# Attention, soft experts and a gated product: copies, splits of weights and sums of the two changes of stage, shared out in another way

**Trace summary.** The page is one execution under the profiler, slowest core; times in us unless marked ns, Lnnn a source line. Parts: engine busy times, 40 slices in busy tenths (PEclk is TensorE's granted clock), DMA queues, the critical chain, the costliest instruction groups (busy, mean ns, idle before and its releaser), DMA issues.

```text
span 1087.2 us, 19249 instructions
## 1 busy us (share of the span) xinstructions
PE 1075.3 (99%) x6746; PEld 968.2 (89%) x6746; DVE 708.1 (65%) x1505; ACT 419.8 (39%) x975; POOL 340.1 (31%) x447
## 2 busy tenths in 40 slices
PE   9999899999999999999999999999999999999999
PEld 7777889899898989989899898989989889899997
DVE  7778967566564656656566564656657677486682
ACT  6888607142341514325152341614324433132230
POOL 1455704032240412214041230403214274154420
PEclk9999999999999999999999999999999999999999
DMA  8752111111111111111112111111211102102002
GB/s 196 188 135 71 41 38 59 40 39 59 45 53 39 39 58 28 50 58 39 39 39 58 39 53 43 39 40 38 59 49 49 37 3 78 39 21 74 25 1 87
DMA packets 91702, 59.27 MB, mean 55 GB/s; under 512 B 32736, under 2 KB 78048, under 8 KB 91648
## 3 DMA queue, kind: packets, MB, share of 16 engines
q1 hardware_dynamic: 90448, 58.27, 18.9%
q10 hardware_dynamic: 1200, 0.30, 0.1%
HBM read 56.15 MB, written 2.40 MB: 54 GB/s over the span
## 4 chain that ended last, share of the span: by engine, by line
PE 94%; DVE 2%; SPq 1%; issue 1%; POOL 1%; DMA 0%; ACT 0%; DVEq 0%
PE bank L1872 14%; PE bank L1873 14%; PE bank L1874 14%; PE bank L1747 14%; PE bank L1749 14%; PE bank L1748 14%; PE bank L1732 2%; PE bank L1695 2%; PE bank L1626 1%; DVE kept_c L1245 1%; SPq L502 0%; PE bank L1584 0%; PE bank L1666 0%; DMA nat<-in_k 0%; PE bank L1769 0%
## 5 line engine op out<-in xcount | busy, mean ns | idle before, releaser
L1872 PE MATMUL bank<-w2h,hh 128*128 128x512 f32 x680 | 266.9, 392 | 2.1 <-DVE w2l L1302 2.1
L693 POOL TENSOR_TENSOR hl<-kept_c,hh 128x320 fp32r<-128x320 f32 (+1 forms) x128 | 104.6, 818 | 523.7 <-ACT kept_c L892 523.7
L1873 PE MATMUL bank<-w2l,hh 128*128 128x512 f32 x680 | 265.5, 390 | 0.0
L1874 PE MATMUL bank<-w2h,hl 128*128 128x512 f32 x680 | 265.4, 390 | 0.0
L1414 DVE SCALAR_TENSOR_TENSOR acc<-bank,P,acc 128x512 f32<-128x512 f32 x135 | 101.4, 751 | 195.5 <-PE bank L1874 195.5
L1747 PE MATMUL bank<-xh,w1h 128*128 128x320 f32 (+1 forms) x704 | 210.0, 298 | 3.4 <-DVE kept_c L1245 3.2
L1245 DVE TENSOR_TENSOR kept_c<-bank,kept_c 128x256 f32<-128x256 f32 (+1 forms) x440 | 183.8, 453 | 38.0 <-PE bank L1749 34.6
L1749 PE MATMUL bank<-xh,w1l 128*128 128x320 f32 (+1 forms) x704 | 208.3, 296 | 0.0
L1748 PE MATMUL bank<-xl,w1h 128*128 128x320 f32 (+1 forms) x704 | 208.3, 296 | 0.0
L890 ACT ACTIVATE hh<-kept_c 128x256 fp32r<-128x256 f32 (+1 forms) x256 | 113.2, 443 | 155.3 <-DVE kept_c L1245 155.3
L791 ACT ACTIVATE kept_one<-bank 128x256 f32<-128x256 f32 (+1 forms) x88 | 34.7, 394 | 347.0 <-PE bank L1749 347.0
(11 more groups left out here) (155 smaller groups left out, 1418.1 us busy)
## 6 DMA issues: line engine op xcount, KB each, us to landing
raw<-in_moe_w SPq DMA_DIRECT2D x32, 512.0 KB, 3.6
raw<-in_moe_w SPq DMA_DIRECT2D x32, 256.0 KB, 2.8
raw<-in_moe_w SPq DMA_DIRECT2D x64, 128.0 KB, 2.7
bias<-cum_dram SPq DMA_DIRECT2D x14, 256.0 KB, 3.6
raw<-in_moe_w_a SPq DMA_DIRECT2D x12, 256.0 KB, 2.8
raw<-in_moe_w_b SPq DMA_DIRECT2D x24, 128.0 KB, 2.9
raw<-in_moe_w_out SPq DMA_DIRECT2D x6, 512.0 KB, 3.7
bias_tail<-cum_dram SPq DMA_DIRECT2D x16, 144.0 KB, 4.1
```

The lines of the kernel that those rows point to most:

```text
L693: pool.tensor_tensor(hl[:, 3 - place, columns(b, s)], src[:, 0:width(s)], hh[:, place, columns(b, s)].bitcast(F32), ALU.subtract).then_inc ...
L1872: pe.matmul(bank, hh[:, place, at], w2h[:, place, :], start=(nth == 0), stop=False)
L1873: pe.matmul(bank, hh[:, place, at], w2l[:, place, :], start=False, stop=False)
L1874: ins = pe.matmul(bank, hl[:, 3 - place, at], w2h[:, place, :], start=False, stop=(nth == 3))
```

**Starting point.**

| what | value |
|---|---|
| time, median of 3 runs | 1087.24 us (1087.05 to 1088.56) |
| the profiled execution: time, span | 1089.04 us, 1087.2 us |
| TensorE busy (matmul; weight load) | 1075.3 us, 99%; 968.2 us |
| VectorE, ScalarE, GpSimd busy | 708.1, 419.8, 340.1 us |
| stretch 118 to 124 us: TensorE, VectorE, GpSimd busy | 5.72, 5.86, 5.92 of 6 us |
| stretch 124 to 130 us: the same | 5.82, 5.13, 6.00 of 6 us |
| stretch 130 to 136 us: the same, granted clock | 3.74, 5.80, 4.31 of 6 us, 0.94 |
| stretch 136 to 150 us: the same, granted clock | 14.00, 8.41, 1.83 of 14 us, 0.90 |
| stretch 872 to 878 us: the same, granted clock | 5.06, 5.43, 3.44 of 6 us, 1.00 |
| stretch 878 to 884 us: the same, granted clock | 4.37, 2.76, 6.00 of 6 us, 1.00 |
| VectorE in a round of the gate (as at 157.26 us): copy to acc; idle; from one copy to the next | 0.68 us; 0.40 us; 2.99 us |
| VectorE's two splits of w1 for unit 3 (163.42 and 164.28 us) | 0.95, 1.22 us |

**Task.**

```python
# attention, for each of 2 x 8 heads
s_pos = np.maximum(s, 0.0); cum = np.cumsum(s_pos, axis=-1)
scores = scale * (q @ k^T) + np.minimum(-(cum_i - cum_j), 0.0)      # causal
attn = softmax(scores);  x = attn @ v                               # -> (1152, 512)
# experts, all of them for all tokens
P = np.exp(x @ w_gate - max)
for _ in range(8):
    P /= P.sum(1, keepdims=True) + 1e-09
    P /= P.sum(0, keepdims=True) + 1e-09
    P *= N / E
for e in range(E):
    out += P[:, e:e + 1] * (np.maximum(x @ w1[e], 0.0) @ w2[e])
# gated product
a = out @ w_a;  b = out @ w_b
return (a * b) @ w_out
```

**Patch.** In the first half, ScalarE copies the tiles of results into acc (new `keep_tile`, with a semaphore `acc_copied` of its own) where VectorE did; both weight units of the next half are rounded by ScalarE between those copies and split by VectorE between the tiles of results, as in all other halves, where unit 2 was rounded and split within the sets (its low parts on GpSimd) and unit 3 behind the last tile on VectorE. GpSimd's mixes of units 2 and 3 stand in sets 2 and 3 in place of set 0 and behind set 3. The four parts of w2 are rounded and split two and two in sets 1 and 2, in place of one, two and one in sets 1 to 3. At the passage, VectorE takes the last tile's two sums that don't read the bank (`sum_x2`) behind three more additions of the first set; GpSimd takes both products of the first set ahead of the last tile's low parts; TensorE waits for these low parts at product 6 in place of product 1. In the attention stage, w1's first two units are loaded one period later, and w_gate too. The counts of `acc_done` are lower by one half.

```diff
...
@@ -372,7 +373,7 @@
     W2_WITH = {0: (0, 1), 1: (2,), 2: (3,)}
-    W2_FIRST = {1: (0,), 2: (1, 2), 3: (3,)}
+    W2_FIRST = {1: (0, 1), 2: (2, 3)}
     def hidden_nth(i, half, b):
@@ -569,9 +570,9 @@
         for p in range(PAIRS):
             if p + 2 < PAIRS:
                 load_qk(p + 2)
-            if p in (0, 2):
+            if p in (1, 3):
                 load_unit(p // 2, p // 2, w1f[0, :, :, 0, p // 2, :], w1f[0, :, :, 1, p // 2, :])
-            if p == 1:
+            if p == 2:
                 sp.dma_start(wgf[:, :, :], w_gate.rearrange("(c p) e -> p c e", p=PART)).then_inc(gate_loaded, DMA)
             if p + 2 < PAIRS:
                 load_bias(p + 2)
...
@@ -724,16 +725,15 @@
             for n in range(4):
                 m, s = divmod(n, 2)
                 nth = 4 * h + n
+                if first and n == 3:
+                    mix(3, 1, 2)
                 if not (first and n < 2):
                     low_hidden(8 * e + nth, nth, 2 * h + m, s, 0)
                 if first and n == 2:
-                    low_w1(2, 0, 0)
-                    low_w1(2, 0, 1)
+                    mix(2, 0, 2)
                 low_hidden(8 * e + nth, nth, 2 * h + m, s, 1)
-                if n % 2 == 0 and not (first and n == 2):
+                if n % 2 == 0 and not first:
                     mix(4 * e + 2 * h + 2 + m, m, 2 * e + h + 2)
-            if first:
-                mix(3, 1, 2)
         half_of_sets(0, 0)
         half_of_sets(0, 1)
@@ -777,9 +777,9 @@
             for n, (m, s) in enumerate(ab_sets(g)):
                 j = len(AB_SETS) * g + n
                 multiply(j, n, s, 0)
+                multiply(j, n, s, 1)
                 if j == 0:
                     low_x2_sums(NT - 1)
-                multiply(j, n, s, 1)
                 if n < 2:
                     mix_ab(g, 2 + n)
                 if n in (5, 7) and g + 1 < GROUPS:
@@ -972,12 +972,17 @@
         copy_gate(2, 1, 0)
         copy_gate(3, 1, 1)
+        def keep_tile(tile):
+
+            act.wait_ge(l2_mm, tile + 1)
+            copy(acc[:, tile, :], l2_bank(0, tile)[:, :], acc_copied)
+
         WEIGHED = [(0,), (1, 2), (3, 4), (5, 6)]
         def weigh(tile):
             act.wait_ge(p_done, 1)
-            act.wait_ge(acc_done, tile + 1)
+            act.wait_ge(acc_copied, tile + 1)
             act.activation(acc[:, tile, :], acc[:, tile, :], ACT.Copy, scale=P[:, tile, 0:1]).then_inc(acc_weighed, 1)
         def half_of_sets(e, h):
@@ -991,9 +996,6 @@
                 if not (first and n < 2):
                     keep_one(i, nth, s)
                     high_hidden(i, nth, 2 * h + m, s, 0, 0)
-                if first and n == 2:
-                    high_w1(2, 0, 2, 0, 2)
-                    high_w1(2, 0, 2, 1, 2)
                 if first and n == 3:
                     act.wait_ge(top_neg, 1)
                     act.activation(P[:, :, :], P[:, :, :], ACT.Exp, bias=small[:, 2:3]).then_inc(p_exp, 1)
@@ -1010,10 +1012,16 @@
                 weigh(NT - 1)
         def next_w1(e, h):
-            for place in range(1 if isinstance(e, int) and e == 0 and h == 0 else 0, 2):
+            first = isinstance(e, int) and e == 0 and h == 0
+            for place in range(2):
                 unit = 4 * e + 2 * h + 2 + place
                 for i in range(2):
                     high_w1(unit, place, 2 * e + h + 2, i, 2 * (unit - 1))
+                    if first:
+                        keep_tile(2 * place + i)
+            if first:
+                for tile in range(4, NT):
+                    keep_tile(tile)
         def expert(e):
             for h in range(2):
@@ -1404,13 +1412,10 @@
             half = 2 * e + h
             dve.wait_ge(l2_mm, NT * half + tile + 1)
             bank = l2_bank(half, tile)
-            if isinstance(e, int) and e == 0 and h == 0:
-
-                dve.tensor_copy(acc[:, tile, :], bank[:, :]).then_inc(acc_done, 1)
-                return
-            dve.wait_ge(acc_done, NT * (half - 1) + tile + 1)
             if isinstance(e, int) and e == 0:
                 dve.wait_ge(acc_weighed, tile + 1)
+            else:
+                dve.wait_ge(acc_done, NT * (half - 2) + tile + 1)
             dve.scalar_tensor_tensor(out=acc[:, tile, :], in0=bank[:, :], scalar=P[:, tile, bass.ds(e, 1)],
                                      in1=acc[:, tile, :], op0=ALU.mult, op1=ALU.add).then_inc(acc_done, 1)
@@ -1449,13 +1454,10 @@
                     sinkhorn_columns(tile - 1)
                     if tile < SINKHORN_ROUNDS:
                         sinkhorn_rows()
-                if not first and 0 <= place < 2:
+                if 0 <= place < 2:
                     low_w1(4 * e + 2 * h + 2 + place, place, i)
-                add_tile(e, h, tile)
-            if first:
-                dve.wait_ge(w1_lo, 6)
-                low_w1(3, 1, 0)
-                low_w1(3, 1, 1)
+                if not first:
+                    add_tile(e, h, tile)
         def expert(e):
             for h in range(2):
@@ -1470,6 +1472,21 @@
         half_of_sets(E - 1, 1)
         def low_x2(tile):
+            read_x2(tile)
+            sum_x2(tile)
+
+        def sum_x2(tile):
+
+            for row, m, b, token in tile_runs(tile):
+                if b == 0:
+                    continue
+                to = x2_sums(tile, m)
+                tokens = slice(token, token + m)
+                dve.wait_ge(x2_sum, X2_SUM[tile] + 2)
+                dve.tensor_tensor(to[:, 2, :, :], to[:, 1, :, :], x2raw[:, 0:2, tokens], ALU.subtract).then_inc(x2_sum, 1)
+                dve.tensor_tensor(to[:, 3, :, :], x2raw[:, 2:4, tokens], to[:, 1, :, :], ALU.subtract).then_inc(x2_sum, 1)
+
+        def read_x2(tile):
             bank = X2_BANK[tile % 2][:, :].rearrange("p (c s) -> p c s", c=KC)
             dve.wait_ge(x2_hi, X2_HI[tile, "second" if (tile, "second") in X2_HI else "first"])
@@ -1490,9 +1507,6 @@
                                       ALU.subtract).then_inc(x2_lo, 1)
                     dve.wait_ge(x2_sum, n + 1)
                     dve.tensor_tensor(to[:, 1, :, :], bank[:, 2:4, own], to[:, 0, :, :], ALU.subtract).then_inc(x2_sum, 1)
-                    dve.wait_ge(x2_sum, n + 2)
-                    dve.tensor_tensor(to[:, 2, :, :], to[:, 1, :, :], x2raw[:, 0:2, tokens], ALU.subtract).then_inc(x2_sum, 1)
-                    dve.tensor_tensor(to[:, 3, :, :], x2raw[:, 2:4, tokens], to[:, 1, :, :], ALU.subtract).then_inc(x2_sum, 1)
         for tile in range(NT):
             if tile >= 2:
@@ -1506,14 +1520,18 @@
         add_c00(8 * E, 0, 0)
         add_u2(8 * E, 0, 0)
         add_u3(8 * E, 0, 0)
-        low_x2(NT - 1)
+        read_x2(NT - 1)
+        add_c11(8 * E, 0, 0)
+        add_u4(8 * E, 0, 0)
+        add_c10(8 * E, 0, 0)
+        sum_x2(NT - 1)
         def sum_tile(g, tile):
             half = HALVES + g
             dve.wait_ge(l2_mm, NT * half + tile + 1)
             bank = l2_bank(half, tile)
             if g == GROUPS - 1 and tile == NT - 1:
-                dve.wait_ge(acc_done, NT * (half - 1) + tile + 1)
+                dve.wait_ge(acc_done, NT * (half - 2) + tile + 1)
                 for c in range(2):
                     dve.wait_ge(l2_mm, NT * half + tile + 1 + c)
                     cols = slice(c * DM // 2, (c + 1) * DM // 2)
@@ -1549,11 +1567,13 @@
                     add_u3(i, n, s)
                 for unit, part in lows[0:1]:
                     low_w1(UNITS + GC * g + unit, unit % 2, part)
-                add_c11(i, n, s)
-                add_u4(i, n, s)
+                if j > 0:
+                    add_c11(i, n, s)
+                    add_u4(i, n, s)
                 for unit, part in lows[1:2]:
                     low_w1(UNITS + GC * g + unit, unit % 2, part)
-                add_c10(i, n, s)
+                if j > 0:
+                    add_c10(i, n, s)
                 if n in w2_at(g)[:-1]:
                     low_w2(HALVES + g, w2_at(g).index(n))
                 add_c01(i, n, s)
@@ -1860,13 +1880,13 @@
         def layer2(half, tile, halfway=None):
             bank = l2_bank(half, tile)[:, :]
             if isinstance(half, int) and half == 0:
-                at_least(pe, acc_done, tile - 1)
+                at_least(pe, acc_copied, tile - 1)
             elif isinstance(half, int) and half == 1 and tile < 2:
-                pe.wait_ge(acc_done, NT)
+                pe.wait_ge(acc_copied, NT)
             else:
                 if isinstance(half, int) and half == 1 and tile == 2:
                     pe.wait_ge(p_done, 1)
-                pe.wait_ge(acc_done, NT * half + tile - 2)
+                at_least(pe, acc_done, NT * (half - 1) + tile - 2)
             at = slice(tile * PART, (tile + 1) * PART)
             for nth, place in enumerate((0, 2, 1, 3)):
                 pe.matmul(bank, hh[:, place, at], w2h[:, place, :], start=(nth == 0), stop=False)
@@ -1880,7 +1900,7 @@
             at = slice(tile * PART, (tile + 1) * PART)
```

(15 more changed lines are left out.)

**After the run.** New time over old: 0.9965, so close to no change.

The median is 1084.22 us (1083.38 to 1085.98, 8 runs) against 1087.90 us (1087.04 to 1090.13, 8 runs) of the kernel before beside it: ratio 0.9965, 95% interval 0.9954 to 0.9976. The profiled execution took 1083.52 us with a span of 1081.7 us; that of before took 1089.04 us with 1087.2 us.

What follows compares the result with a forecast made beforehand. TensorE, busy 99% of the span, was taken to bound the kernel, leaving only its gaps. First results 3.7 us plus passage 0.7 us and loads zero gave 4.4 us, hence 1082.8 us, range 1080.8 to 1085.0.

Steps and rivals of the forecast that it cites:

- the passage's share: At the passage, gaps of 0.94 and 1.63 us look like 2.57 us, but most come back; 0.7 us counted.
- The wait of 2.15 us: Before the first results, TensorE waits 2.15 us for VectorE's last split of w2; expected to go almost wholly.
- the relief of GpSimd from its w1 splits: First half: w1 splits leave GpSimd, busy 6.00 of 6 us, so both first-tile inputs are ready before the products end.
- 0.2 us of new waits: At the first results: allowance for new waits within the 3.7 us counted there.
- the mis-sized term: Behind the first-results gap: nine matmuls at about 0.2 us extra, 1.8 us, should run at full clock without the gap.
- VectorE's bank sum: Passage: VectorE waits for GpSimd's product before freeing the bank for set 2, so TensorE waits a few products later.
- The later loads: Attention stage: the later load ends no wait of TensorE; counted as zero.
- The strongest way to a slower kernel: Gate's rounds: w1 splits delay VectorE's sums; TensorE waits about 1 us in four tiles, clock falls (1.8 us); 1088.6 us.

**Why the prediction was right, and where its sum was not.**

The forecast was 1082.8 us (1080.8 to 1085.0), 4.4 us below; measured were 1084.22 us and a ratio that stands for 3.8 us (2.6 to 5.0). Direction, place and the smallness of the passage's share were right. The time lay 1.4 us above the forecast: 0.7 us because the kernel before was slower beside the new one (1087.90) than the 1087.24 us that the forecast started from, and 0.7 us because the gain was smaller.

The traces can be cut at three points that all kernels share: TensorE's wait of 0.28 us at about 120 us, the start of the first tile of results, and VectorE's last addition for the experts. The "early mix" is one of GpSimd's mixes for the gated product, moved from the passage to idle time ahead of it. Lengths in us, one trace each:

| kernel | wait at 120 to first tile | first tile to last addition | last addition to the end |
|---|---|---|---|
| before | 14.17 | 735.43, clock fell | 217.49 |
| before, only w2's parts in the new order | 13.02 | 733.72 | 217.42 |
| after | 11.44 | 733.72 | 216.53 |
| after, w2's parts in the old order | 13.72 | 735.43, clock fell | 216.60 |
| the change in the first half alone | 11.44 | 733.72 | 217.36 |
| that, and the early mix | 11.45 | 733.71 | 216.62 |
| after, and the early mix | 11.44 | 733.72 | 213.87 |

- **What bounds, and where the change acts.** The prediction had TensorE bound, at 99% busy, with the gain only in its gaps. It holds: the profiled executions differ by 5.5 us of span, of which 2.83 lie ahead of the first tile, 1.71 in the clock behind it, and 0.96 from the passage on (0.80 by the next shared wait).
- **The main cause: the first tile no longer waits for the last split of w2.** The wait of 2.15 us is gone; the tile's first matmul starts 0.15 us behind the last of the products'. With only the order of w2's parts put back in the new kernel, a wait of 2.39 us came back and the median rose by 3.2 us, to 1087.42. With only that order changed in the old kernel, the wait went too, and 2.2 us were won by the ratio of 0.998. But half of the gap of 2.3 us came back inside the sets: to the first tile, the order alone wins 1.15 us, the rest of the change without it 0.45, and both together 2.73. The change in the first half alone gave a ratio of 0.9965, the same as the whole change.
- **The prediction credited the relief of GpSimd from its w1 splits with getting that tile's other input ready.** It was not needed for that: with these splits left on GpSimd the wait went all the same. What the rearrangement gives is that the earlier splits of w2 do not lengthen the sets. Two splits of w2 on VectorE take 2.37 us beside GpSimd's mix and 1.29 us where GpSimd is idle; without moving the mix, TensorE waited 0.75 us in the sets. And ScalarE, no longer rounding w1 in set 2, delivers sooner, so VectorE's idle 0.87 us at 125.1 us in the kernel before is gone. The last product starts 0.53 us earlier (131.30 against 131.83). The prediction allowed 0.2 us of new waits here; it should have added some 0.5 us of gain. Which part of the rearrangement gives it (the mixes, the w1 splits, ScalarE's rounding or its copies to acc) no run separates.
- **The clock: the mis-sized term.** The prediction took 1.8 us for nine slow matmuls, and the profiled executions differ by 1.71 us there (735.43 against 733.72). But it subtracted them from the median of 1087.24 us, while the trace was of an execution of 1089.04 us. Behind an idle stretch of 2.1 us and more, the clock falls in some executions and not in others: one trace with the same wait, of 2.13 us, shows matmuls of 0.39 us throughout. Of executions with such a stretch 22% had a mean clock of 1.000, of those without 60%; with TensorE held idle for 3.09 us in the new kernel and nothing else changed, 1 of 10 had it, against 6 of 14. The median of the three first runs was most likely an execution without a fall, since in 64 later ones of the kernel before those at 1.000 lie at 1086.92 to 1087.65 us and the others from 1088.28 us up. The lowest times, free of falls on both sides, are 1087.04 and 1083.38 us: 3.7 us apart, of which the traces place 2.83 us ahead of the first tile and 0.80 in the passage. The clock adds to the mean gain about one more us: over all executions the means are 1088.76 us (72) and 1084.27 us (14), 4.5 us apart. That this equals the forecast of 4.4 is partly luck, for the forecast had too little for the first tile and a whole fall for the clock.
- **The passage.** The forecast was 0.7 us in place of the 2.57 that the two waits suggest; measured were 0.80 us in the traces, and 0.6 us between the lowest times with this part of the change alone. Most of the chain was right: GpSimd's next product stands behind the low parts of the last tile and a mix. The engine named at its end was wrong: not VectorE's bank sum but ScalarE's copy of a bank, queued behind a rounding that waited 6.25 us for GpSimd, holds TensorE, for 1.93 us. With that mix moved to where GpSimd is idle, the wait vanishes and the time falls by 3.1 us more, to 1080.90 us beside 1084.04 us (2.5 us between the lowest times). With the mix moved but the old order kept, only 0.7 us is won, with the new order alone 0.8, with both 3.5: two holders in a row, and removing one shows the other.
- **The later loads.** Counted as zero; alone they gave a ratio of 1.0006 (0.9996 to 1.0015).
- **The strongest way to a slower kernel**, w1 splits between the gate's rounds that deliver the sums late, did not come about: TensorE shows no wait from 131 to 881 us in the new kernel. VectorE's rounds held the splits of 0.95 and 1.22 us in nearly the time that the copies to acc and its idle 0.4 us had taken (a round with the longer split took 3.03 us, where 2.99 is usual).

**What to carry to other kernels.**

A wait that two engines hold one behind the other gives back little when only one is relieved (here 0.7 or 0.8 us of 3.5); before you count it, look what stands next in each in-order queue, and move work that depends on nothing recent (here a mix) to where that engine is idle. An idle stretch of the bound engine may cost its clock as well, but as a chance: compare the trace with the median before you subtract it, since they may be of different sorts. Place splits with both inputs in SBUF on VectorE where GpSimd rests. And when a step is moved earlier to end a wait, look at what it pushes back there: half of the 2.3 us came back until the other engines' work was moved too.

**What the runs showed of the hardware.**

- TensorE's granted clock fell to half behind idle stretches of 2.15, 2.39 and 3.09 us before the first tile. Behind 2.13 us there it fell in one trace and stayed in another, and behind the wait of 1.91 to 1.93 us in the passage it fell in two traces of six. It stayed behind 1.15 us in the one trace with it. A fall at the first tile cost 1.7 us (735.43 against 733.72 us of the same work), one in the passage 0.9 (217.42 against 216.53 in two traces of the kernel after). It makes groups of times some 1.7 us apart: 1087.0, 1088.9 and 1090.4 us for the kernel before. The Trainium skill says in "TensorE: Matmul & The Clock Gate", Part 1, that the gate has only two states, 1.2 and 2.4 GHz; the rows here agree: with TensorE held idle for 3.09 us, 0.50 stands in the middle of the fall and 1.00 outside it, and 0.76 and 0.89 in the 2 us at its edges.
- Two of VectorE's splits of 128x512, both inputs in SBUF, took 1.29 us with GpSimd idle and 2.37 us beside it.
